# Attention, routed experts and a dense block on one core: opening, second rotation and end of the attention block reordered

### Which function is being tuned?

```python
q_rot, k_rot = (rotate(q), rotate(k))            # 4 x 8 x 576 x 64
scores = scale * np.matmul(q_rot, k_rot.transpose(0, 1, 3, 2))
attn = softmax(scores)                           # over the keys
x = (attn @ v).transpose(0, 2, 1, 3).reshape(2304, 512)
...
xn = x / (np.linalg.norm(x, axis=-1, keepdims=True) + 1e-06)
en = expert_emb / (np.linalg.norm(expert_emb, axis=-1, keepdims=True) + 1e-06)
logits = xn @ en.T / tau
expert_idx = np.argmax(logits, axis=1)
for e in range(8):
    mask = expert_idx == e
    out[mask] = gate_w[mask, None] * (np.maximum(x[mask] @ w1[e], 0.0) @ w2[e])
...
h = out @ w_in
result = (h - np.tanh(h)) @ w_out                # 512 -> 2048 -> 512
```

### What does the change do?

- Opening: the norm of the expert embeddings and the scaling of the fold matrix by it are taken out of the opening. The sine table is loaded on SP's queue as its second transfer; cosine is ACT's first. k of the first pair is stacked for one head ahead of the rotated q, for the other behind it. The 18 unread products ahead of the first score are gone (the sync on `emb_root` with them).
- Second rotation: VectorE does the first addition; GpSimd finishes k before q, and k is stacked as soon as it is done.
- End: the norm of the embeddings (a PE product, a ScalarE root, Newton steps on VectorE) and the sums over heads are spread over the last `body`; the logits are scaled in `choose`, which handles the first 12 of 18 row tiles ahead of the last fold and the other 6 in `route`. The last fold does the tail product first. The four operations for the slot stand behind `slot_hot`.
- Start of the experts: the first products wait for the high part of x alone; the unread transposes ahead of them are 12, not 20.

```diff
@@ sync
             sp.dma_start(raw[:, 1::2, :], qk[0, :, 1::2, :]).then_inc(first_k_in, 16)
+            sp.dma_start(sin_sb[:, 1, :], a["sin"]).then_inc(tables_in, 16)
             sp.dma_start(raw[:, 0::2, :], qk[0, :, 0::2, :]).then_inc(first_q_in, 16)
...
             sp.wait_ge(first_k_done, 1)
-            stack_k(0, (first_a, stack_in[0]))
+            stack_k(0, (0,), first_a)
+
+            sp.wait_ge(rope_done, 1)
+            stack_k(0, (1,))
...
+            sp.wait_ge(second_k_done, 1)
+            stack_k(1)
+
             sp.wait_ge(rope_done, 2)
-            stack_k(1)
             stack_q(1)
@@ gpsimd
+            def second_pair():
+                pool.wait_ge(mult_done, 2)
+                pool.wait_ge(first_a, STACKS // 2)
+                pool.wait_ge(stack_in[0], stacks_of(0, 1))
+                nc.gpsimd.tensor_tensor(hi[:, 1, :], by_cos[:, 1, :], by_sin[:, 1, :], ALU.add).then_inc(second_hi, 1)
+                pool.wait_ge(second_summed, 1)
+                pool.wait_ge(second_hi, 1)
+                nc.gpsimd.tensor_tensor(lo[:, 1, :], rotated[:, 1, :], hi[:, 1, :].bitcast(F32),
+                                        ALU.subtract).then_inc(second_k_done, 1)
...
-            add_up(1, 0, 1, first=True)
-
-            pool.wait_ge(consts_in, 16 * 6)
-            pool.wait_ge(emb_scale, 1)
-            by_emb = emb_n[:, 4, :].unsqueeze(1).to_broadcast([P, PB, E])
-            nc.gpsimd.tensor_tensor(fold_sb[:, :, 0:E], fold_sb[:, :, 0:E], by_emb, ALU.mult)
-            nc.gpsimd.tensor_tensor(fold_sb[:, :, FW:FP], fold_sb[:, :, FW:FP], by_emb, ALU.mult).then_inc(fold_scaled, 1)
+            second_pair()
@@ tensor
+            def router_norm():
+                pe.wait_ge(exp_done, PAIRS * TILES)
...
+                for c in range(DC):
+                    last = nc.tensor.matmul(norm_ps, sums_r[:, 1, :].bitcast(F32), emb_sq[:, c, :], start=c == 0,
+                                            stop=c == DC - 1)
+                last.then_inc(emb_summed, 1)
...
+                    elif i == 3:
+                        router_norm()
...
-            pe.wait_ge(emb_root, 1)
-            keep_running(18)
+            pe.wait_ge(rope_done, 1)
+            pass
...
-            fold_b(PAIRS - 1, folded[0], folded_mix)
+            pe.wait_ge(o_evac, PAIRS * 2 - 1)
+            pe.wait_ge(tail_evac, 1)
+            rhs = fold_sb[:, PB - 1, :]
+            for h in range(2):
+                nc.tensor.matmul(folded_mix, out_tail[:, h, :, :].rearrange("p u s -> p (u s)"), rhs, start=h == 0, stop=h == 1)
+
+            pe.wait_ge(o_evac, PAIRS * 2)
+            for j in range(FULL):
+                last = nc.tensor.matmul(folded[0][:, j, :], out_t[:, 1, j * P:(j + 1) * P], rhs[:, E:FP], start=True, stop=True)
+            last.then_inc(fold_ready, 1)
@@ scalar
+            def root():
+                act.wait_ge(emb_summed, 1)
+                nc.scalar.activation(emb_n[:, 1, :], norm_ps, ACT.Sqrt, bias=least).then_inc(emb_root, 1)
+
+            body(PAIRS - 1, 1, last=True, extra=((5, root),))
...
-            act.wait_ge(first_set, 1)
+            act.wait_ge(first_slot, 1)
@@ vector
+            def choose(at):
+                some = [P, E, at.stop - at.start]
+                of, top, mine = raw_l[:, :, at], norm[:, 2, at], base[:, :, at]
+                chain(nc.vector.tensor_tensor(of, of, emb_n[:, 4, :].unsqueeze(2).to_broadcast(some), ALU.mult))
+                chain(over_experts(top, of, ALU.max))
+                chain(nc.vector.tensor_tensor(mine, of, top.unsqueeze(1).to_broadcast(some), ALU.is_ge))
+                chain(nc.vector.tensor_tensor(mine, mine, rank_w.unsqueeze(2).to_broadcast(some), ALU.mult))
+                chain(over_experts(best[:, at], mine, ALU.max))
+                nc.vector.tensor_tensor(chosen[:, :, at], mine, best[:, at].unsqueeze(1).to_broadcast(some),
+                                        ALU.is_equal).then_inc(hot_done, 1)
...
+            def router_sums(i):
+                if i == 0:
+                    dve.wait_ge(route_in, 16 * 4)
+                    nc.vector.tensor_tensor(emb_sq[:], emb_sb[:], emb_sb[:], ALU.mult).then_inc(emb_squared, 1)
+                    chain(nc.vector.reciprocal(inv_tau, tau_sb))
+                if i in (1, 2, 4, 5):
+                    at = (0, 0, 3, 0, 6, 9)[i]
+                    add_heads(slice(at, at + 3))
+                if i == 7:
+                    dve.wait_ge(emb_root, 1)
+                    newton(chain, nc, emb_n[:, 2, :], emb_n[:, 1, :], norm_ps, emb_n[:, 3, :])
+                    chain(nc.vector.tensor_scalar(emb_n[:, 4, :], emb_n[:, 2, :], inv_tau, None, ALU.mult))
...
+            dve.wait_ge(mult_done, 2)
+            nc.vector.tensor_tensor(rotated[:], by_cos[:], by_sin[:], ALU.add).then_inc(second_summed, 1)
@@ experts, tensor
-                pe.wait_ge(x_split, 1)
+                pe.wait_ge(x_hi_done, 1)
...
-            for _ in range(20):
+            for _ in range(12):
                 nc.tensor.transpose(y_ps[:, 0:P], id_sb[:], id_sb[:])
```

More of the change, by code:

```diff
@@ L220, in attention @@
         acc_tail = [ps[:, CUT - MAIN // 2 - P:CUT - MAIN // 2], ps[:, CUT + MAIN // 2:CUT + MAIN // 2 + P]]
-        norm_ps = ps[:, 3072:3072 + E]
+        norm_ps = ps[:, 1600:1600 + E]
         total_ps = ps[:, 0:2 + E * T]
@@ L232, in attention @@
         consts_in = sem("consts_in")
-        emb_in = sem("emb_in")
         route_in = sem("route_in")
         tri_in = sem("tri_in")
-        tau_in = sem("tau_in")
         first_k_in = sem("first_k_in")
@@ L273, in attention @@
         tail_done = sem("tail_done")
+        tail_evac = sem("tail_evac")
         late_ready = sem("late_ready")
@@ L277, in attention @@
         emb_summed = sem("emb_summed")
-        emb_clamped = sem("emb_clamped")
         emb_root = sem("emb_root")
-        emb_scale = sem("emb_scale")
-        fold_scaled = sem("fold_scaled")
+        second_summed = sem("second_summed")
+        second_hi = sem("second_hi")
+        second_k_done = sem("second_k_done")
         sums_set = sem("sums_set")
@@ L294, in attention @@
         first_set = sem("first_set")
+        first_slot = sem("first_slot")
         block = ctx.enter_context(nc.Block())
@@ L328, in load_v, with stack_k @@
                         sp.dma_start(raw_v[TAIL:P, TILES + 1, :], one[MAIN:S, :]).then_inc(v_in, 16)
-            def stack_k(r, landed=None):
-                landed = landed or (stack_in[r], stack_in[r])
-                for u in range(2):
+            def stack_k(r, heads=range(2), landed=None):
+                for u in heads:
                     both = qk_split[u * DH:(u + 1) * DH, :, 1, :].bitcast(F32)
                     for half in range(2):
-                        sp.dma_start(k_st[r][u][half * DH:(half + 1) * DH, :, :].bitcast(F32), both).then_inc(landed[u], 16)
+                        sp.dma_start(k_st[r][u][half * DH:(half + 1) * DH, :, :].bitcast(F32),
+                                     both).then_inc(landed or stack_in[r], 16)
             def stack_q(r):
@@ L397, in _ @@
             sp.dma_start(token[:], a["token"]).then_inc(route_in, 16)
+            sp.dma_start(emb_sb[:], a["emb_t"].rearrange("(c p) e -> p c e", p=P)).then_inc(route_in, 16)
+            sp.dma_start(tau_sb, a["tau"].partition_broadcast(P)).then_inc(route_in, 16)
             body(0, 0, first=True)
@@ L475, in _ @@
             sp.wait_ge(x_stored, 16 * 2 * (B + 1))
-            sp.wait_ge(route_in, 16 * 2)
+            sp.wait_ge(route_in, 16 * 4)
             sp.wait_ge(zeroed, 16 * (MT - T))
@@ L502, in split_v, with add_up @@
                                         ALU.subtract).then_inc(v_done, 1)
-            def add_up(k, stacked, count, first=False):
+            def second_pair():
[7 more added lines that the diff above has]
+                                        ALU.subtract).then_inc(second_k_done, 1)
+                nc.gpsimd.tensor_tensor(hi[:, 0, :], by_cos[:, 0, :], by_sin[:, 0, :], ALU.add).then_inc(hi_rope, 1)
+                pool.wait_ge(hi_rope, 1)
+                nc.gpsimd.tensor_tensor(lo[:, 0, :], rotated[:, 0, :], hi[:, 0, :].bitcast(F32),
+                                        ALU.subtract).then_inc(rope_done, 1)
+            def add_up(k, stacked, count):
                 pool.wait_ge(mult_done, k + 1)
                 nc.gpsimd.tensor_tensor(rotated[:], by_cos[:], by_sin[:], ALU.add)
-                if first:
-                    pool.wait_ge(first_a, STACKS // 2)
                 pool.wait_ge(stack_in[stacked], stacks_of(stacked, count))
                 nc.gpsimd.tensor_tensor(hi[:], by_cos[:], by_sin[:], ALU.add).then_inc(hi_rope, 1)
-                if not first:
-                    pool.wait_ge(scores_ready, (k - 1) * TILES)
+                pool.wait_ge(scores_ready, (k - 1) * TILES)
                 pool.wait_ge(hi_rope, k)
@@ L671, in fold_b @@
                 last.then_inc(fold_ready, 1)
+            def router_norm():
```

(54 more changed lines are left out.)

### What does the profiler show before the change?

The page is one execution under the profiler, slowest core; times in us unless marked ns, Lnnn a source line. Parts: engine busy times, 40 slices in busy tenths (PEclk is TensorE's granted clock), DMA queues, the critical chain, the costliest instruction groups (busy, mean ns, idle before and its releaser), DMA issues. The chain is left out here.

```text
span 1070.4 us, 18726 instructions
## 1 busy us (share of the span) xinstructions
PE 998.2 (93%) x5702; PEld 887.1 (83%) x5703; DVE 597.4 (56%) x1196; ACT 582.3 (54%) x1276; POOL 424.8 (40%) x228
## 2 busy tenths in 40 slices
PE   3899999999998799999999949999999999999996
PEld 3799899899997678888888747888989899898985
DVE  5577777777776741111111117776666666666664
ACT  2577777777776542322222226665565666656553
POOL 2998878888710259479967011210000000000000
PEclk9999999999999799999999979999999999999999
DMA  8767656565742465334431023420000000000001
GB/s 244 184 193 196 176 158 167 168 184 165 255 112 70 157 213 173 118 108 139 146 107 43 22 79 88 118 70 31 1 29 0 0 29 0 29 0 0 30 1 29
DMA packets 57203, 108.00 MB, mean 101 GB/s; under 512 B 18240, under 2 KB 23872, under 8 KB 54848
## 3 DMA queue, kind: packets, MB, share of 16 engines
q1 hardware_dynamic: 49552, 89.61, 28.5%
q0 software_dynamic: 3440, 11.27, 3.5%
q10 hardware_dynamic: 4160, 6.44, 1.7%
HBM read 61.89 MB, written 17.03 MB: 74 GB/s over the span
## 5 line engine op out<-in xcount | busy, mean ns | idle before, releaser
L1633 PE MATMUL hd_ps<-y_hi,w_hi 128*128 128x384 f32 x384 | 131.8, 343 | 8.1 <-DVE g_sb L1804 7.9
L1702 ACT ACTIVATE mag<-hd_ps 128x384 f32<-128x384 f32 x96 | 47.2, 492 | 153.1 <-PE hd_ps L1633 150.7
L1633 PE MATMUL hd_ps<-y_hi,w_lo 128*128 128x384 f32 x384 | 130.0, 338 | 0.0
L1633 PE MATMUL hd_ps<-y_lo,w_hi 128*128 128x384 f32 x384 | 129.8, 338 | 0.0
L1001 DVE TENSOR_REDUCE neg_max<-ps 128x1 f32<-128x576 f32 x144 | 108.1, 750 | 30.2 <-PE ps L573 27.6
L1017 DVE TENSOR_TENSOR pt_lo<-ps,pt_hi 128x512 fp32r<-128x512 f32 x144 | 99.2, 689 | 44.0 <-ACT pt_hi L776 42.4
L776 ACT ACTIVATE pt_hi<-ps 128x512 fp32r<-128x512 f32 x144 | 86.8, 604 | 60.0 <-PE ps L620 58.6
L1651 PE MATMUL o_ps<-w_hi,g_hi 128*128 128x512 f32 x288 | 115.1, 400 | 2.2 <-DVE g_lo L1813 2.2
L1813 DVE TENSOR_TENSOR g_lo<-g_sb,g_hi 128x384 fp32r<-128x384 f32 x96 | 53.5, 558 | 112.9 <-ACT g_hi L1717 112.9
L1651 PE MATMUL o_ps<-w_lo,g_hi 128*128 128x512 f32 x288 | 114.6, 398 | 0.0
L1651 PE MATMUL o_ps<-w_hi,g_lo 128*128 128x512 f32 x288 | 113.8, 395 | 0.0
(11 more groups left out here) (224 smaller groups left out, 2371.5 us busy)
## 6 DMA issues: line engine op xcount, KB each, us to landing
k_st<-qk_split SPq DMA_DIRECT2D x64, 288.0 KB, 4.5
raw_qk<-in_qk SPq DMA_DIRECT2D x14, 1152.0 KB, 5.3
w_stage<-in_w SPq DMA_DIRECT2D x28, 512.0 KB, 3.5
q_st<-qk_split SPq DMA_DIRECT2D x60, 144.0 KB, 3.4
y_rows<-y_row ACTq DMA_DIRECT2D x20, 256.0 KB, 2.2
raw_v<-in_v SPq DMA_DIRECT2D x32, 128.0 KB, 2.2
w_stage<-in_w_in SPq DMA_DIRECT2D x8, 512.0 KB, 3.7
token_rows<-in_w_out SPq DMA_DIRECT2D x16, 256.0 KB, 3.0
```

Of the source, the lines that this page charges most:

```text
L1633: op = nc.tensor.matmul(hd_ps[f % 2][:, 0:G], w[:, c, cols], y[:, c, :], start=c == 0 and h == 0, stop=c == DC - 1 and h == 2)
L1702: nc.scalar.activation(mag[r][:], hd_ps[r][:, 0:G], ACT.Abs).then_inc(mag_done, 1)
```

### What were the times without the change?

| what | value |
|---|---|
| time, median of 3 runs | 1072.72 us (1072.02 to 1073.09) |
| the profiled execution: its own time | 1072.64 us |
| the profiled execution: span of the profile | 1070.4 us |
| PE busy | 998.2 us (93%) |
| DVE, ACT, POOL busy | 597.4, 582.3, 424.8 us |
| granted TensorE clock, mean | 0.984 |

### What was predicted before the run?

PE was taken to bound the kernel almost everywhere, so gains in the opening and at the end of attention would arrive in full: -4.2 - 1.7 + 1.3 - 0.7 = -5.3 us, giving 1067.4 us, 8 in 10 between 1064.2 and 1070.6.

### Faster or slower?

The kernel needs nearly the same time, 0.4% less.

The changed kernel takes 1068.5 us (median of 9, 1066.62 to 1070.26), the kernel before in the same comparison 1072.39 us (median of 9, 1071.18 to 1073.88): 3.9 us less, ratio 0.996, 95% interval 0.995 to 0.997. The profiled execution took 1069.58 us, its span is 1067.6 us against 1070.4 us.

What follows compares the result with a forecast made beforehand.

Steps and rivals of the forecast that it cites:

- The opening: Before body 0: second pair's k issued near 24 us, its q landing near 34.5; body 0 begins some 4.2 us earlier.
- its way to a slower kernel: Slower fast pace without unread products, body 1 waiting on GpSimd's third rotation, 3 us lost in last body: about 1075 us; 0.06.
- The tables: Opening: sine table, landing at 8.57 us, comes 1.8 us earlier; first score moves from 21.55 to about 19.7 us.
- The unread products: Ahead of the first score: the 18 cost and buy nothing; first scores take 283 ns each behind them.
- The last body: Last attention round: embedding's product, root with table load and six Newton operations, in a loop with small gaps, lose 1.3 us.
- Routing: End of attention: tail product ahead, choosing for 6 row tiles, slot operations moved, first weights fetched earlier: 1.7 us won.
- the tail product ahead: End of attention: tail product goes first, so VectorE's 0.66 us wait shrinks by about 0.5 us.
- choosing and the slot operations: End of attention: choosing for 6 row tiles, not 18, saves about 0.45 us; four slot operations moved, 0.75 us.
- The start of the experts: Eight of the 20 transposes (2.35 us) dropped and first expert products started earlier: about 0.7 us won.

### Why was the prediction right, and what it mis-sized?

The forecast was 1067.4 us, 5.3 us less than before, with 1064.2 to 1070.6 us as the range. Measured were 1068.5 us, 3.9 us less. Direction and range held; the sum was 1.4 us too large, and its largest term was mis-sized.

**The main cause.** The attention block begins earlier: from body 1, the second of its sixteen rounds, every round of the changed kernel runs 2.4 to 2.6 us ahead of the kernel before (two profiles), and nothing takes that back before the last body. Most of this lead comes from one step, a 16 KB transfer of the expert embeddings that no longer stands ahead of the cosine and sine tables. With the embeddings' transfer and norm out of the opening and all the rest of the opening in its old order, the lead was 2.26 us at body 1 and 1.63 us ahead of the last body, and the kernel took 1069.59 us against 1072.5. With the new opening but its transfers put back in their old order, the lead at body 1 fell to 0.65 us, and the kernel took 1070.2 us where the changed one took 1068.4 on the same chip. All the reordering of the opening together adds 0.1 to 0.4 us at body 1 and 0.7 to 1.0 us ahead of the last body; in the times it can't be told from nothing (ratio to the kernel before 0.9972, interval 0.9963 to 0.9981, without it; 0.996 and 0.9965, intervals up to 0.997 and 0.9978, with it). Inside it two steps work against each other. The first pair's k, stacked in two parts, holds up the first q: 0.5 to 0.6 us at the first score, 1.0 us on GpSimd, by a comparison of eight profiles; no kernel changed it alone. The new second rotation makes that good: put back alone, with k still in two parts, the kernel took 1070.97 us and the lead at body 1 fell to 0.74 us.

The rest of the 3.9 us comes from the end and the later stages. In two profiles of kernels without the new end, 32.2 and 32.7 us pass from the last value product to the second expert tile, in the seven with it 28.8 to 31.7, on average 30.3: 2.1 us less. Against these stands a last body that takes 1.7 us longer. About 1.2 us are won between the last expert tile and the tenth dense result, 63.9 and 63.7 us without the new end and 62.3 to 63.1 with it, in code that the change doesn't touch. 2.5 + 2.1 - 1.7 + 1.2 is 4.1, near the 3.9 measured. Why the last of these terms comes out on one side in all seven profiles isn't known; the forecast had no such term, and without it the gain would have been nearer 3 us. That the sum came within 1.4 us of the measured time is in part luck.

The new opening alone took 1070.33 us, 2.2 us less than before, and the kernel with the new end and the old order of the opening 1069.59 us, 2.9 us less. These add up to more than 3.9 because the sine came early in both.

**The opening, forecast at 4.2 us.** This step failed by its size: body 0 does begin 3.95 us earlier (34.94 against 38.89 us), but the forecast held that behind the opening nothing else is close, and took this for the gain of the whole kernel, of which 2.4 to 2.6 us are left at body 1. Body 1 needs the third pair, whose k goes out only 1.26 us earlier, at 44.43 us, and PE waits for its q. The forecast named that wait only in its way to a slower kernel and gave it no price in the sum. With the third pair's k also finished and stacked ahead of its q, the lead at body 1 became 3.57 us, stayed up to the last body, and the kernel took 1066.95 us. So 1.1 to 1.2 us is what the third pair's stacking gives back.

**The tables, forecast at 1.8 us for the first score.** The size was right (1.6 to 1.8 us), the reason left open. The forecast laid it to traffic that the change puts behind the sine, and didn't say which. With sine left on its old queue behind cosine, and only the embeddings' transfer gone from ahead of it, sine was there at 6.52 us, nearly as early as the 6.23 and 6.46 us of the changed kernel. With the embeddings ahead of both tables it was 8.57 and 8.80 us. So the 16 KB of embeddings held it up, and taking them out is enough. A sine 2.3 us earlier gave a first score only 1.8 us earlier: first q took 6.16 us from issue to the first score and 5.54 us before, with its k stacked beside it in two parts.

**The unread products, forecast to cost and buy nothing.** Right. With the 18 put back the first eight score products again took 2.26 us, the lead at body 1 was 2.84 us, and the time, 1067.24 us, can't be told from the changed kernel's.

**The last body, forecast at 1.3 us lost.** It lost 1.7 us in all seven profiles with the new end, and nothing in the one with the new opening alone. The rows put 0.8 us to the norm's product (0.95 us on PE, no wait around it), and the rest to the 1.28 us table load and the Newton operations, which stand between PE and the next rounding; no kernel moved one of them alone.

**Routing, forecast at 1.7 us won.** From the last value product to the row numbers the changed kernel took 16.6 us, before 17.8: 1.15 us. The steps on VectorE are there (0.31 us for the tail product ahead, forecast 0.5; 1.26 for choosing and the slot operations, forecast 1.2), and 0.42 us went again behind them, where the products of the row numbers took 4.03 us instead of 3.63: they began at 356.70 us, and the granted clock was 0.50 from 357 us on; before, they began at 359.14 us, and it was 1.00 until 360 us. In the other profiles with the new end this stretch took 15.2 to 16.3 us, and 17.6 us with the new opening and the old end; the means differ by 1.8 us, so the forecast's 1.7 us is right, and the first profile is the worst of the seven.

**The start of the experts, forecast at 0.7 us won.** In the first profile it was a loss of 0.17 us: 12 transposes took 2.41 us, 20 took 2.35 before, since PE's granted clock was 0.50 there from 367 to 370 us, and in the kernel before 1.00 from 367 us on. Over all profiles, from the row numbers to the second expert tile, it is 14.5 us in the mean of seven and 14.4 and 15.1 us in the two without the new end: 0.3 us won, half of the forecast. In the kernel with the old order of transfers, whose code is the same here, the 12 took 1.47 us at 1.00. In these rows, fewer unread products shorten this stretch only where the clock is up. The Trainium skill, page "TensorE: Matmul & The Clock Gate", section "What's actually happening", says that the number of slow products at a warm-up varies from run to run. The traces agree: 1.47, 2.41 and 2.76 us for the same 12 transposes.

### What carries over to other kernels?

When a change starts the first stage of a pipeline earlier, follow the same change one and two stages on: the gain is what the slowest feeder lets through, here the third pair's rotation on GpSimd, and not what the first stage shows. Look at what stands ahead of a large transfer on its queue, small transfers too. When a change is a bundle, put each part back alone and also run the old order with only one part new: here the first made the second rotation look like half of the gain, and only the second showed that it mostly repays the cost of another part. Where several small terms lie beside a clock that rises and falls, compare many profiles at fixed landmarks: from the last value product to the end the lead grew by 1.9 us in one profile of the changed kernel and by 3.3 us in the other.

### What was not expected of the hardware?

- A transfer of 16 KB, in pieces of 8 floats, ahead of the two tables on one queue delayed their landing by 1.6 to 1.8 us after issue (cosine 4.8 against 3.0 us, sine 6.9 against 5.3 us). By its bytes it is 6% of one table. Behind cosine on the same queue it left cosine at 2.8 us.
- Where the first pair's k was stacked in two parts, the second issued beside q on another queue, the first score came 6.0 to 6.2 us after q's issue and GpSimd's operation behind it 8.4 to 8.5 us after; where k went out whole ahead of q it was 5.5 us and 7.4 us.
- The new kernel's times spread over 3.6 us (1066.62 to 1070.26), and the 21 runs of the kernel before in each later group over 3.6 and 3.9 us, while the new kernel's opening repeats within 0.3 us and its last body within 0.05 us. In the seven profiles with the new end the difference sits behind the attention block: 28.8 to 31.7 us from the last value product to the second expert tile. The granted clock in the 5 us from 365 us on was 0.50 in the one with 31.7 us and 1.00 in the two with less than 29; the four between had 0.50 to 0.68.
- At the start of the kernel the granted clock in the rows does not tell the pace. The first eight scores took 2.26 us, 283 ns a product, in every profile, at a shown clock of 1.00 in the kernel before and in the changed one and of 0.50 with the unread products put back. The 18 unread products ahead of them took 4.18 us, 232 ns each, at 1.00. Four score products in 0.70 us, 175 ns each, first appear at 41 to 45 us in all nine profiles. In two of them, with the new opening alone and with the second rotation put back, four products took 0.80 us already at 30 to 31 us, and four took 1.30 us again at 36 to 38 us.
